# Four 64x64 tiles of TensorE's array, three TT buffers and another order inside the delta rule's step

### Which function is being tuned?

```python
k_n = k / (np.linalg.norm(k, axis=-1, keepdims=True) + 1e-06)
for t in range(S):
    kt, vt, bt = (k_n[:, :, t], v[:, :, t], beta[:, :, t, None])
    y[:, :, t] = np.einsum('bhd,bhde->bhe', q[:, :, t], state)
    v_old = np.einsum('bhde,bhd->bhe', state, kt)
    state = state + bt[:, :, :, None] * np.einsum('bhd,bhe->bhde', kt, vt - v_old)
...
# x: (3072, 384): rows with x @ w_skip > 0 go through the expert that argmax(x @ w_gate) names
y[mask] = gate_w[mask, None] * (np.maximum(xc[mask] @ w1[e], 0.0) @ w2[e])
...
h = np.maximum(x @ w_in, 0.0)
return (h * h @ w_out).astype(np.float32)
```

### What was edited?

Odd heads keep their columns of keys and queries and their state in the other half of the partitions (`of_state(h, b)`, and the last line of the diff for the input), so that gram matrices, keys on the state, the state's part of the output and the state's change run on all four 64x64 quarters of the array; `correct` and `from_chunk` stay on two. Odd and even heads write different PSUM banks (`ky`, `mz`), and each half of a gram matrix's work is now the even or the odd heads. `TT` has three buffers in place of two and `Rs` two in place of one. All grams come in one go after the first `level_x`; keys on the state come one level earlier, the first solve moves behind `level_x(1)`, the correction behind `level_x(2)`, the second solve behind `level_tu(3)`, `from_chunk` and the state's change behind `transposes(1)`, and the turning of the output rows into columns moves to the next step, in `gA`. VectorE, ScalarE and GpSimd follow in the same order (VectorE's is shown). In steps 2 to 22 TensorE has five matmuls of 512 columns more (`turns_in`, three and two), whose results nobody reads.

```diff
-        Rs, KG = sb("Rs", [P, H, D]), sb("KG", [P, 2, H, D])
+        Rs, KG = sb("Rs", [P, 2, H, D]), sb("KG", [P, 2, H, D])
...
-        TT = sb("TT", [P, 2, H, P], F16)
+        TT = sb("TT", [P, 3, H, P], F16)
...
-        bX, bU, gA, gB, zb, yb, kb, mb = (ctx.enter_context(nc.psum_tensor(n, [P, 512], F32)) for n in (
-            "bX", "bU", "gA", "gB", "zb", "yb", "kb", "mb"))
+        bX, bU, gA, gB = (ctx.enter_context(nc.psum_tensor(n, [P, 512], F32)) for n in ("bX", "bU", "gA", "gB"))
+        ky, mz = (ctx.enter_context(nc.psum_tensor(n, [P, 2, 512], F32)) for n in ("ky", "mz"))
+        mb, zb = mz[:, 0], mz[:, 1]
+        K_AT, Y_AT = 0, G * D
...
-        halves = (slice(0, G), slice(G, H))
+        halves = (slice(0, H, 2), slice(1, H, 2))
...
-        def of_state(b):
-
-            return slice(CH * b, CH * b + D)
+        def of_state(h, b):
+
+            at = CH * (b ^ h % 2)
+            return slice(at, at + D)
+
+        def of_parity(ps, at, h):
+
+            return ps[:, h % 2, at + D * (h // 2):at + D * (h // 2 + 1)]
+
+        def by_parity(ps, at):
+
+            return ps[:, :, at:at + G * D].rearrange("p a (k d) -> p k a d", d=D)
+
+        def paired(ap):
+
+            return ap.rearrange("p (k a) d -> p k a d", a=2)
...
+                gram_drain(0)
+                if inverse:
+                    dve.wait_ge(ks_full, i + 1)
+                    dve.wait_ge(v_scaled, i + 1)
+                    if i >= 2:
+                        dve.wait_ge(rmz_ready, i - 1)
+                    dve.tensor_tensor(paired(Rs[:, par]), paired(R[:, par, :, D:2 * D]), by_parity(ky, K_AT),
+                                      ALU.subtract).then_inc(r_ready, 1)
+                level(1)
+                gram_drain(1)
+                level(2)
+                if inverse:
+                    dve.wait_ge(r_high, i + 1)
+                    dve.tensor_tensor(Rp[:, 1], Rs[:, par], Rp[:, 0], ALU.subtract).then_inc(r_low, 1)
+                if post:
+                    dve.wait_ge(bz_full, i)
+                    dve.wait_ge(rmz_ready, i)
+                    dve.tensor_tensor(Er[:], RmZ[:], by_heads(mb), ALU.subtract).then_inc(er_ready, 1)
+                level(3)
+                if post:
+                    dve.wait_ge(e_high, i)
+                    dve.tensor_tensor(Ep[:, 1], Er[:], Ep[:, 0], ALU.subtract).then_inc(e_low, 1)
...
-                def gram_of(half):
+                def gram_all():
                     if not gram:
                         return
-                    if half == 0:
-                        pe.wait_ge(in_kq[(i + 1) % KQB], 16 * ((i + 1) // KQB + 1))
-                    for h, b in pairs(range(H)[halves[half]]):
-                        of = kq[of_state(b), (i + 1) % KQB, h]
-                        last = pe.matmul((gA, gB)[half][quadrant(b), P * (h % G):P * (h % G + 1)], of[:, 0:CH], of,
+                    pe.wait_ge(in_kq[(i + 1) % KQB], 16 * ((i + 1) // KQB + 1))
+                    for h, b in pairs():
+                        of = kq[of_state(h, b), (i + 1) % KQB, h]
+                        last = pe.matmul((gA, gB)[h % 2][quadrant(b), P * (h // 2):P * (h // 2 + 1)], of[:, 0:CH], of,
                                          start=True, stop=True)
-                    last.then_inc(g_full[half], 1)
+                        if h >= H - 2 and b == 1:
+                            last.then_inc(g_full[h % 2], 1)
...
+                def from_state():
+
+                    if inverse:
+                        pe.wait_ge(r_ready, i + 1)
+                    for h, b in pairs():
+                        at = of_state(h, b)
+                        last = pe.matmul(of_parity(ky, Y_AT, h)[quadrant(b)], kq[at, (i - 1) % KQB, h, CH:P],
+                                         St[at, (i - 1) % 2, h], start=h < 2, stop=False, skip_group_check=True)
+                    last.then_inc(y_begun, 1)
+
+                def from_chunk():
+
+                    pe.wait_ge(z_ready, i)
+                    pe.wait_ge(y_begun, i)
+                    for h, b in pairs():
+                        last = pe.matmul(of_parity(ky, Y_AT, h)[quadrant(b)], BA[quadrant(b), (i - 1) % BAB, h, CH:P], Z[quadrant(b), h],
+                                         start=False, stop=True, skip_group_check=True)
+                    last.then_inc(y_full, 1)
...
-                        last = pe.matmul(mb[of_state(b), D * h:D * (h + 1)], KG[quadrant(b), n, h], Z[quadrant(b), h],
+                        last = pe.matmul(of_parity(mz, 0, h)[of_state(h, b)], KG[quadrant(b), n, h], Z[quadrant(b), h],
                                          start=True, stop=True)
...
-                        last = pe.matmul(of_head(kb, h, b), kq[of_state(b), i % KQB, h, 0:CH], St[of_state(b), i % 2, h],
+                        at = of_state(h, b)
+                        last = pe.matmul(of_parity(ky, K_AT, h)[quadrant(b)], kq[at, i % KQB, h, 0:CH], St[at, i % 2, h],
                                          start=True, stop=True)
                     last.then_inc(ks_full, 1)
 
...
+                def solve_right():
+
+                    pe.wait_ge(r_low, i)
+                    if i >= 2:
+                        pe.wait_ge(s_ready, min(i - 1, PAIRS - 2))
+                    pe.wait_ge(u_drained, 5 * i)
+                    solve(Rp, z0_full, True)
+
+                def rows_by_columns():
+
+                    pe.wait_ge(xs_ready, i - 1)
+                    if gram:
+                        pe.wait_ge(ba_done[0], i + 2)
+                    for a in range(3):
+                        last = pe.transpose(gA[:, C * a:C * (a + 1)], xs[:, par, C * a:C * (a + 1)], cst[:, C_ID:C_ID + P])
+                    last.then_inc(xt_full, 1)
...
+                gram_all()
+                level_tu(0)
+                if inverse:
+                    keys_on_state()
+                level_x(1)
+                first_turns(4)
+                if i == 1:
+                    turns_beside(3)
+                if post:
+                    solve_right()
+                if lg:
+                    rows_by_columns()
+                if i == PAIRS:
+                    turns(3)
+                level_tu(1)
+                if post:
+                    from_state()
+                level_x(2)
+                if post:
+                    correct()
+                level_tu(2)
+                if inverse and lg:
+                    pe.wait_ge(xts_ready, i - 1)
+                    turns_in(gA[:], 3)
+                first_turns(4)
+                if i == PAIRS:
+                    turns(7)
+                level_x(3)
                 if lg:
                     if i == 2:
                         pe.wait_ge(in_cst, 48)
-                    pe.wait_ge(s_ready, min(i - 1, PAIRS - 2))
+                    pe.wait_ge(er_ready, min(i, PAIRS))
                     pe.wait_ge(xts_ready, i - 1)
                     if i > PAIRS:
                         pe.wait_ge(rank_used, BATCHES)
...
                     for a in range(3):
                         last = pe.matmul(mb[:, LG_AT:LG_AT + W9], xTs[:, i % 2, a], w9[:, a], start=(a == 0), stop=(a == 2))
                     last.then_inc(lg_full, 1)
-                if post:
-                    if i == 1:
-                        turns_in(gA[:], 3)
-                    pe.wait_ge(r_low, i)
-                    pe.wait_ge(u_drained, 5 * i)
-                    solve(Rp, z0_full, True)
-                    if i == 1:
-                        turns_in(gA[:], 4)
-                level_tu(0)
-                gram_of(0)
-                level_x(1)
                 first_turns(4)
-                if i == PAIRS:
-                    turns(3)
-                if post:
-                    correct()
-                level_tu(1)
-                gram_of(1)
-                level_x(2)
-                if inverse:
-                    keys_on_state()
-                level_tu(2)
-                first_turns(4)
-                if i == PAIRS:
-                    turns(7)
+                transposes(0)
+                level_tu(3)
+                if gram and lg:
+                    pe.wait_ge(ba_done[1], i + 2)
+                    turns_in(gB[:], 2)
                 if post:
                     pe.wait_ge(e_low, i)
                     solve(Ep, dz_full, False)
-                    from_state()
-                level_x(3)
-                first_turns(4)
+                first_turns(3)
+                level_x(LAST)
+                transposes(1)
+                first_turns(2)
                 if post:
                     from_chunk()
                 if i == PAIRS:
                     pe.wait_ge(er_ready, i)
                     rank(BATCHES - 1)
-                level_tu(3)
-                transposes(0)
-                first_turns(3)
                 if post and i <= PAIRS - 2:
                     state_change()
-                level_x(LAST)
-                transposes(1)
```

(104 more changed lines are left out.)

62 lines of the change are left out of this document (18 added, 44 removed).

### Where does the old version spend its time?

How to read it: one execution, slowest core, us unless ns; L and a number is a source line. 1 busy time by engine, 2 the same in 40 slices (tenths; PEclk the granted TensorE clock), 3 DMA queues, 4 the chain that set the end, 5 groups by cost and what they waited for, 6 DMA issues and landing times.

```text
span 963.4 us, 27643 instructions
## 1 busy us (share of the span) xinstructions
PE 933.9 (97%) x11714; PEld 838.7 (87%) x11715; DVE 496.7 (52%) x994; ACT 445.0 (46%) x803; POOL 316.2 (33%) x305
## 2 busy tenths in 40 slices
PE   8999999999999997999999899999999999999998
PEld 4889888888888874999999698999989999999897
DVE  5666767678677653454645633333333343343332
ACT  5666666666665660455455333333333333332322
POOL 6456567566667653366465300000000000000000
PEclk9999999999999999999999999999999999999999
DMA  7343443544332311265665600010100200100200
GB/s 211 111 118 100 117 121 99 182 125 145 118 98 81 99 42 32 78 225 179 220 241 186 213 1 1 32 35 1 66 1 1 65 0 0 65 0 0 66 1 33
DMA packets 39224, 84.47 MB, mean 88 GB/s; under 512 B 9656, under 2 KB 29786, under 8 KB 36816
## 3 DMA queue, kind: packets, MB, share of 16 engines
q1 hardware_dynamic: 36176, 77.89, 25.9%
q0 software_dynamic: 2944, 5.05, 1.5%
HBM read 67.16 MB, written 17.42 MB: 88 GB/s over the span
## 4 chain that ended last, share of the span: by engine, by line
PE 90%; DVE 5%; DMA 2%; issue 1%; ACT 1%; POOL 1%; DVEq 0%; POOLq 0%
PE acc L1535 21%; PE h L1519 21%; PE h L1433 7%; PE acc L1447 7%; PE bX L812 4%; PE bX L829 3%; PE bU L833 3%; PE mb L886 3%; PE yb L902 3%; PE yb L895 3%; PE kb L923 3%; PE gB L852 2%; PE gA L852 2%; DVE X L658 2%; PE mb L910 2%; PE zb L873 2%
## 5 line engine op out<-in xcount | busy, mean ns | idle before, releaser
L1396 DVE SCALAR_TENSOR_TENSOR sqr<-h,relu 128x512 f32<-128x512 f32 x96 | 66.4, 692 | 183.7 <-ACT relu L1283 183.7
L1283 ACT ACTIVATE relu<-h 128x512 f32<-128x512 f32 x96 | 57.3, 597 | 191.8 <-PE h L1519 191.6
L1535 PE MATMUL acc<-w_hi,hl 128*128 128x384 f32 x384 | 129.7, 338 | 0.0
L1535 PE MATMUL acc<-w_hi,hh 128*128 128x384 f32 x384 | 129.6, 337 | 0.0
L1535 PE MATMUL acc<-w_lo,hh 128*128 128x384 f32 x384 | 129.1, 336 | 0.0
L658 DVE TENSOR_TENSOR X<-bX,cst 128x512 f16<-128x512 f32 x120 | 82.6, 689 | 89.8 <-PE bX L812 85.5
L1519 PE MATMUL h<-xh,w_hi 128*128 128x512 f32 x288 | 115.1, 400 | 0.0
L1519 PE MATMUL h<-xh,w_lo 128*128 128x512 f32 x288 | 114.0, 396 | 0.0
L1519 PE MATMUL h<-xl,w_hi 128*128 128x512 f32 x288 | 113.8, 395 | 0.0
L1399 DVE TENSOR_TENSOR hl<-sqr,hh 128x512 fp32r<-128x512 f32 x96 | 66.5, 692 | 67.1 <-ACT hh L1285 67.1
L1285 ACT ACTIVATE hh<-sqr 128x512 fp32r<-128x512 f32 x96 | 60.8, 633 | 73.1 <-DVE sqr L1396 73.1
(11 more groups left out here) (167 smaller groups left out, 1982.4 us busy)
## 6 DMA issues: line engine op xcount, KB each, us to landing
raw<-wts SPq DMA_DIRECT2D x18, 1536.0 KB, 6.8
kq<-kqT SPq DMA_DIRECT2D x24, 448.0 KB, 4.1
R<-kv SPq DMA_DIRECT2D x24, 384.0 KB, 4.3
x_rows<-xs SPq DMA_DIRECT2D x48, 192.0 KB, 4.4
rows_in<-x_rows SPq DMA_DIRECT2D x8, 768.0 KB, 4.6
kn<-k_rows SPq DMA_DIRECT2D x24, 192.0 KB, 2.6
out<-rows_out SPq DMA_DIRECT2D x24, 192.0 KB, 1.9
raw_w<-first_w SPq DMA_DIRECT2D x24, 128.0 KB, 3.5
```

Of the source, the lines that this page charges most:

```text
L1283: act.activation(relu[:, f % 2], hb[f % 2][:], ACT.Relu).then_inc(m_relu, 1)
L1396: dve.scalar_tensor_tensor(out=sqr[:, f % 2], in0=hb[f % 2][:], scalar=0.0, in1=relu[:, f % 2], op0=ALU.max, op1=ALU.mult).then_inc(m_sqr, 1)
L1535: last = pe.matmul(acc[sub][:, 0:DM], h[:, f % 4, sub * P:(sub + 1) * P], w[1][:, f // 8].rearrange("p (f d) -> p f d", f=8)[:, f % 8], st ...
```

### How long did it take before?

| What | Value |
|---|---|
| time, median of 3 runs | 964.66 us (964.27 to 968.64) |
| the profiled execution | 965.13 us, span 963.4 us, mean granted clock 0.996 |
| PE busy over the span | 933.9 us (97%) |
| DVE, ACT, POOL busy over the span | 496.7, 445.0, 316.2 us |
| 100 to 300 us: PE busy | 193.6 of 200 us, granted clock 1.00 |
| 100 to 300 us: DVE, ACT, POOL busy | 147.3, 127.5, 129.1 of 200 us |

### Faster or slower?

New time over old: 1.0085, so slower.

| What | Before | Changed |
|---|---|---|
| median | 964.89 us (10 runs, 963.63 to 968.64) | 974.52 us (10 runs, 966.57 to 979.08) |
| ratio of changed to before | | 1.0085, 95% interval 1.0052 to 1.0118 |
| profiled execution, mean granted clock | 965.13 us, 0.996 | 966.57 us, 0.989 |
| PE busy from 30 to 366 us | 324.6 us | 296.9 us |
| a step, median of 21 (shortest) | 14.40 us (14.06) | 14.05 us (13.33) |

The change made the kernel 0.85% slower. A step is counted from one update of the state `St` on VectorE to the next.

What follows compares the result with a forecast made beforehand. TensorE was taken to bound the delta rule's steps; the quarters' gain less new waits gave 12.9 us in place of 14.1 us, 28 us over some 23 steps, about 1 us given back: 937 us, range 920 to 957 us.

Steps and rivals of the forecast that it cites:

- TensorE limits the step before, and its side work can be shortened: Delta rule's steps: TensorE is the limit at 14.1 us; floor near 11 us, some 3 us of side work.
- Four quarters take 2.7 us from the groups of a step: Grams, state products and one 0.92 us group, 5.5 us a step: four running in the time of two saves 2.7 us.
- The five unread matmuls, 1.1 us, lie mostly where TensorE waits anyway: In a step on TensorE: five unread matmuls of about 0.2 us each, 1.1 us, mostly in existing waits.
- The new order makes 0.5 to 1 us of new waits, so a step takes 12.9 us: State's change before the next first drain, gram drains among early levels: 0.5 to 1 us waits; 12.9 for 14.1 us.
- The shorter step is gained 23 times: Delta rule's steps: 1.2 us less over some 23 steps, 28 us; the feed-forward parts stay.
- The way to the other side ends at 974 us: Delta rule's steps: no gain for 48-column products, unread matmuls eat the grams' 1 us, later drains; 974 us, chance 0.08.
- late state change: Part of the way to 974 us: the later state change delays each step's first drain by 0.4 us.

### Why was the prediction wrong?

The main cause: with the odd heads on the other quarters TensorE's work became shorter, and the time saved turned into rests of TensorE and a lower clock. In the trace from 30 to 366 us, which are the delta rule's steps, it is busy 27.7 us less. Of that, 13.1 us are rests in which it waits for the next piece of its own program (14.1 us against 1.0 us before) and 9.3 us are rests for VectorE's masked `X` (17.5 against 8.2 us). Behind the longer rests it runs several us at 1.2 GHz. That trace is of the fastest of ten executions, 966.57 us at a clock of 0.989. The ten have a median of 974.52 us and a median clock of 0.982, against 0.994 for the kernel before. The missing 1.2% of some 965 us are 12 us at most, an estimate. What the slower executions rest for has no trace.

Point by point:

- *TensorE limits the step before, and its side work can be shortened.* Right. An undisturbed step (the shortest, which comes again and again) fell from 14.06 to 13.33 us. With the odd heads put back on the same two quarters, in the new order, it is 14.78 us.
- *Four quarters take 2.7 us from the groups of a step.* Right in kind, and too high. The groups before sum to 5.4 us and not to 5.5, which changes nothing. Keys on the state went from 1.14 to 0.68 us, and so did the state's part of the rows; the state's change went from 0.92 to 0.63 us, both grams from 2.18 to 1.11 us: 2.3 us by the groups' printed lengths. Over an undisturbed step TensorE is busy for 13.84 us before and for 11.92 us in the changed kernel without its unread matmuls: 1.9 us less.
- *The five unread matmuls, 1.1 us, lie mostly where TensorE waits anyway.* Right for an undisturbed step: 0.3 us of them is on the path (13.33 against 13.04 us without them). The sum didn't go by it: 14.1 less 2.7 plus 0.5 to 1 us is 11.9 to 12.4 us, and 12.9 us has another 0.5 to 1 us in it, which only these matmuls can be. Without them the kernel took 967.79 us, 6.7 us less than the changed one, although its clock was lower, 0.976 against 0.982.
- *The new order makes 0.5 to 1 us of new waits, so a step takes 12.9 us.* The waits are about right: without the unread matmuls TensorE rests for 1.1 us of an undisturbed step, against 0.2 us before. The step is 0.4 us longer than forecast: the quarters took off 0.8 us less than forecast, and the unread matmuls cost less than the sum had for them. Most of the larger waits come where the new order puts the last output rows and the state's change between the last level and the next first one, and VectorE's state update and small work ahead of the first drain. TensorE waits there for 0.35 to 1.6 us in 16 steps. With the small work moved behind that drain the waits for VectorE fell from 17.5 to 10.3 us and the time from 974.52 to 969.05 us, a difference that isn't clear of the noise.
- *The shorter step is gained 23 times.* This is the step that failed. The sum put everything that isn't in an undisturbed step at nothing: the supply of program text, the longer waits of single steps, and the clock. With the 0.73 us that an undisturbed step did gain, 23 times, the kernel would take 948 us, still within the range of 920 to 957 us. But the mean of 21 steps did not fall: it rose from 14.39 to 14.51 us. It stands 1.18 us above the undisturbed step, against 0.33 us before, 18 us more over the 21 steps. The terms at nothing measured 13.1 us of rests for text, 9.3 us of rests for VectorE, and 5 us at most, an estimate, for three stretches of 3.4 us at 1.2 GHz. That is more than 18 us, so in part one takes the place of another, and what each cost by itself wasn't measured. The one rest for text of 1.0 us was in the trace of before, and it was the sign that the supply was barely in time.
- *The way to the other side ends at 974 us.* The figure was met by luck. It had the quarters gain nothing for products of 48 columns, and those gained 0.46 us a group; it had the grams' gain eaten by the unread matmuls, and of these 0.3 us was on the path. Only its late state change is in the trace.

What speaks for the supply as a cause and not a companion: with the same instructions used up more slowly, on two quarters, the rests for text were 3.5 us in place of 14.1 us. With the same busy time made of 58 instructions fewer a step (the state's part of the rows left out, three long unread matmuls in its place) such rests were 8.4 us, the mean step fell from 14.51 to 14.06 us, the undisturbed one stayed at 13.33 us, and the median clock was 0.991 in place of 0.982. At all 15 rests of the changed kernel a transfer of program text had begun 2.2 to 2.8 us before TensorE went on; in all eight kernels together that holds for 69 of the 80 rests that no semaphore ends.

The pace is one part of it. Another, by the traces, is data on the same DMA engines: all 15 late pieces began after 3 us in which these were busy for a share of 0.67 to 1.00, and none of the 39 pieces after less traffic was followed by a rest. The kernel before has the same bursts and rested once. No run changed the traffic, so this part is read from traces and not tried.

What stays open is a law. Before, TensorE began 50 instructions (matmuls and weight loads) per us of an undisturbed step and rested 1.0 us for text; with 58 fewer a step it began 49 per us and rested 8.4 us, so the pace alone doesn't set the rests. In the kernel without unread matmuls, moving the state's part of the rows to a less dense place left them at 10.6 us beside 11.0 us, and in the changed kernel 66 instructions a step more raised them only to 16.3 us. Each kernel has one profile, and how much the rests differ from one execution to the next isn't known.

What the four quarters were worth at all: in the new order, 982.94 us without them and 974.52 us with them. The new order with its unread matmuls alone thus cost some 18 us against before (964.89 us), and the quarters gave 8.4 us back of the 33 us that 1.4 us a step would be. They can pay: with the unread matmuls left out and the state's part of the rows moved one level later the kernel took 958.15 us, 0.7% less than the kernel before.

### What carries over to other kernels?

Where an engine is 97% busy and its groups are made shorter, price the next limits before multiplying by the number of steps: the other engines' place in the chain, the stream of the engine's own instructions, and the clock. A single short "issue" rest that splits a group, with a transfer of the instruction queue some 2.4 us ahead of its end, says that the program arrives barely in time. There, look at what data moves just before it, and count instructions as well as their lengths: here 58 fewer a step for the same busy time took 0.45 us off the mean step. Judge by the mean of all steps and by the clock of several runs, since the shortest step shows only what is possible.

### What did the runs show of the hardware?

- Groups of 64x64 float32 matmuls on four quarters, odd and even heads in different PSUM banks, start 10 ns apart in pairs; 32 pieces of 48 columns take 0.68 us in place of 1.14 us, even though every piece has its own weight load, and the weight loads of the pairs start 10 ns apart too.
- TensorE can stand still inside a group for 0.2 to 3.6 us, with no semaphore, until 2.2 to 2.8 us after a 16 KB transfer of its program begins.
- Transfers of program text begin late behind data: in the changed kernel one began 9.0 us after the one before it, where the mean distance is 5.1 us, after 3 us with the DMA engines 0.96 busy, and TensorE rested 2.88 us.
- The changed kernel's three rests of 1.60 us or more from 30 to 366 us were each followed by 3 to 4 us at mostly 1.2 GHz; another of 1.59 us, ending at 162.36 us, was not. Without the unread matmuls a rest of 2.79 us was followed by 8 us at 1.2 GHz.
